# Turning x of expert tiles 8 to 30 by DMA transposes of 16-bit planes instead of on TensorE

## The edit

For tiles 8 to 30 TensorE no longer turns x. VectorE splits `x_row` into two planes of 16-bit halves (`split_x`, one buffer, at the end of its work on tile t-3), the SP queue turns them in one DMA transpose, and ScalarE joins the turned planes in `h_row`, copies them to the PSUM bank and casts the high part. One more tile (7) is peeled from the loops. The ring of gathered tiles has 6 buffers instead of 7, and `xT_halves` takes the space; tile 24 is gathered and stored before the loop, and in the SP queue the store of tile t+4 and the load of its row stand ahead of the transposes of h of tile t.

```diff
-RING = 7
+RING = 6
...
-LOOPED = BY_PE + 2
+LOOPED = BY_PE + 3
+X_BY_PE = LOOPED
...
+            x_halves = x_first[:, F // DM, :].bitcast(U16).rearrange("p (half f) -> p half f", half=2)
+            xT_halves = sb("xT_halves", [P, 2, 2, DM], U16, where=room)
...
+            for t in range(FIRST + RING, 2 * NT + 1):
                 store_tile(t)
...
+            def load_next_row(t):
+
+                if t - ROWS < X_BY_PE:
+                    sp.wait_ge(x_turned, t - ROWS + 1)
+                else:
+                    sp.wait_ge(x_split, t - ROWS - X_BY_PE + 1)
                 load_row(t)
-            for t in range(TILES - FIRST, TILES - 1):
+
+            def turn_x_halves(t):
+
+                sp.wait_ge(x_split, t - X_BY_PE + 1)
+                if t - 2 >= X_BY_PE:
+                    sp.wait_ge(x_joined, 2 * (t - 2 - X_BY_PE) + 1)
+                sp.dma_start_transpose(xT_halves[:, t % 2].rearrange("p a (c m) -> p (a c) m", m=P), x_halves.rearrange("p a f -> p (a f)")).then_inc(x_halves_turned, 16)
+
+            for t in range(FIRST + ROWS, X_BY_PE):
+                load_next_row(t)
+            turn_halves(BY_PE)
+            load_next_row(X_BY_PE)
+            turn_halves(BY_PE + 1)
+            load_next_row(X_BY_PE + 1)
+            turn_x_halves(X_BY_PE)
+            load_next_row(X_BY_PE + 2)
+            turn_halves(BY_PE + 2)
+            load_next_row(X_BY_PE + 3)
+            turn_x_halves(X_BY_PE + 1)
+            turn_x_halves(X_BY_PE + 2)
+            for t in range(LOOPED, TILES - 1):
+                if t + 4 < TILES:
+                    if t + 4 > 2 * NT:
+                        store_tile(t + 4)
+                    load_next_row(t + 4)
                 turn_halves(t)
+                if t + 3 < TILES:
+                    turn_x_halves(t + 3)
```

GpSimd gathers one tile more in each of its earlier groups. On ScalarE, with `at` counting the uses:

```diff
+            def xT_of_halves(t, odd):
+
+                at = (t - X_BY_PE) * 2
+                act.wait_ge(x_halves_turned, 16 * (t - X_BY_PE + 1))
+                nc.scalar.copy(row_words[:, 0], xT_halves[:, odd]).then_inc(x_joined, 1)
+                act.wait_ge(xT_lo_ready, t)
+                act.wait_ge(x_joined, at + 1)
+                nc.scalar.copy(xT_bank, h_row[:, 0:DM]).then_inc(x_joined, 1)
+                act.wait_ge(h_done, t + 1)
+                act.wait_ge(x_joined, at + 2)
+                nc.scalar.copy(xT_hi[:].rearrange("p c m -> p (c m)"), xT_bank).then_inc(xT_hi_ready, 1)
+
             def tile(t, odd):
                 halve(t)
-                xT_out(t + 1)
+                if is_later(t + 1, X_BY_PE):
+                    xT_of_halves(t + 1, 1 - odd)
+                else:
+                    xT_out(t + 1)
                 hT_of_halves(t - 1, 1 - odd)
...
+            store_row(BY_PE - 1)
+            tile(BY_PE + 2, BY_PE % 2)
+            with act.Fori(0, (TILES - 3 - LOOPED) // 2) as j:
...
```

On VectorE:

```diff
+            def split_x(t, half, uses):
+
+                dve.wait_ge(x_row_loaded[half], 16 * uses)
+                if is_later(t, X_BY_PE + 1):
+                    dve.wait_ge(x_halves_turned, 16 * (t - X_BY_PE))
+                nc.vector.tensor_copy(x_halves, x_row[:, half, :].bitcast(U16).rearrange("p (f half) -> p half f", half=2)).then_inc(x_split, 1)
...
-            with dve.Fori(0, (TILES - 2 - LOOPED) // 2) as j:
+            split_x(X_BY_PE, *row_of(X_BY_PE))
+            y_out(BY_PE - 1)
+            tile(BY_PE + 2, BY_PE % 2)
+            split_x(X_BY_PE + 1, *row_of(X_BY_PE + 1))
+            split_x(X_BY_PE + 2, *row_of(X_BY_PE + 2))
+            assert (TILES - 3 - LOOPED) % 2 == 0 and ROWS == 2
+            with dve.Fori(0, (TILES - 3 - LOOPED) // 2) as j:
                 for i in range(2):
                     t = j * 2 + (LOOPED + i)
+                    half, uses = row_of(LOOPED + i + 3)
                     y_out(t - 3)
                     tile(t, (LOOPED + i) % 2)
-            y_out(TILES - 5)
-            tile(TILES - 2, TILES % 2)
+                    split_x(t + 3, half, j + uses)
+            for t in range(TILES - 3, TILES - 1):
+                y_out(t - 3)
+                tile(t, t % 2)
```

On TensorE:

```diff
-            def tile(t, odd, half, uses):
+            def tile(t, odd):
 
                 older, newer = weights_of(t - 2), weights_of(t)
                 first_of(t, newer)
-                turn_x(t + 1, half, uses)
                 second_of(t - 2, odd, older, free_after=t - 3)
 
             pe.wait_ge(tables_done, TABLE)
@@ -1643,12 +1709,12 @@
                 first_of(BY_PE + part, newer)
                 turn_x(BY_PE + part + 1, *row_of(BY_PE + part + 1))
                 second_of(BY_PE - 1, (BY_PE - 1) % 2, older, (part,), free_after=BY_PE - 2)
-            assert (TILES - 2 - LOOPED) % ROWS == 0 and ROWS == 2
-            with pe.Fori(0, (TILES - 2 - LOOPED) // ROWS) as j:
-                for i in range(ROWS):
-                    half, uses = row_of(LOOPED + i + 1)
-                    tile(ROWS * j + LOOPED + i, (LOOPED + i) % 2, half, j + uses)
-            tile(TILES - 2, TILES % 2, *row_of(TILES - 1))
+            tile(BY_PE + 2, BY_PE % 2)
+            with pe.Fori(0, (TILES - 3 - LOOPED) // 2) as j:
+                for i in range(2):
+                    tile(2 * j + LOOPED + i, (LOOPED + i) % 2)
+            for t in range(TILES - 3, TILES - 1):
+                tile(t, t % 2)
```

More of the change, by code:

```diff
@@ L191, in build @@
             h_halves = sb("h_halves", [P, 2, 2, BANK], U16, where=room)
+            even_hT_halves = sb("even_hT_halves", [P, 2, 2, BANK], U16, where=room)
             y_row = sb("y_row", [P, DM], where=room)
-            even_hT_halves = sb("even_hT_halves", [P, 2, 2, BANK], U16, where=room)
             odd_hT_halves = x_first[:, 0:F // DM, :].rearrange("p r d -> p (r d)").bitcast(U16).rearrange("p (b half f) -> p b half f", b=2, half=2)
             hT_halves_of = [even_hT_halves, odd_hT_halves]
+            x_halves = x_first[:, F // DM, :].bitcast(U16).rearrange("p (half f) -> p half f", half=2)
+            xT_halves = sb("xT_halves", [P, 2, 2, DM], U16, where=room)
         with ExitStack() as room:
@@ L242, in build @@
         h_half_done = sem("h_half_done"); halved = [sem(f"halved{i}") for i in range(2)]; halves_turned = [sem(f"halves_turned{i}") for i in range(2)]; joined = [sem(f"joined{i}") for i in range(2)]
-        h_joined = sem("h_joined"); hT_hi_ready = sem("hT_hi_ready"); hT_lo_ready = sem("hT_lo_ready")
+        h_joined = sem("h_joined"); x_split = sem("x_split"); x_halves_turned = sem("x_halves_turned"); x_joined = sem("x_joined"); hT_hi_ready = sem("hT_hi_ready"); hT_lo_ready = sem("hT_lo_ready")
         y_ready = sem("y_ready"); y_stored = sem("y_stored")
@@ L454, in _ @@
                 load_row(t)
-            for t in range(FIRST + RING, 2 * NT):
+            for t in range(FIRST + RING, 2 * NT + 1):
                 store_tile(t)
[L457 to L462, removed]
-                load_row(t)
-            for t in range(TILES - FIRST, TILES - 1):
+            def load_next_row(t):
[3 more added lines that the diff above has]
+                    sp.wait_ge(x_split, t - ROWS - X_BY_PE + 1)
+                load_row(t)
+            def turn_x_halves(t):
[20 more added lines that the diff above has]
+                    load_next_row(t + 4)
                 turn_halves(t)
+                if t + 3 < TILES:
+                    turn_x_halves(t + 3)
             for t in range(TILES - 3, TILES):
@@ L673, in _ @@
                 fetch(source_of(2), c)
-            gather_tiles(FIRST + 2 * RING, 2 * NT)
+            gather_tiles(FIRST + 2 * RING, 2 * NT + 1)
             pool.wait_ge(second_lo, len(SECOND))
@@ L678, in _ @@
             load_weights(source_of(2), 2, source_of(3))
-            gather_tiles(2 * NT, 2 * NT + 3)
+            gather_tiles(2 * NT + 1, 2 * NT + 4)
             load_weights(source_of(3), 3, source_of(4))
-            gather_tiles(2 * NT + 3, TILES)
+            gather_tiles(2 * NT + 4, TILES)
             for e in range(4, E):
@@ L898, in _ @@
             tile(BY_PE + 1, (BY_PE + 1) % 2)
-            with act.Fori(0, (TILES - 2 - LOOPED) // 2) as j:
+            store_row(BY_PE - 1)
+            tile(BY_PE + 2, BY_PE % 2)
+            with act.Fori(0, (TILES - 3 - LOOPED) // 2) as j:
                 for i in range(2):
@@ L903, in _ @@
                     tile(t, (LOOPED + i) % 2)
-            store_row(TILES - 5)
-            tile(TILES - 2, TILES % 2)
+            for t in range(TILES - 3, TILES - 1):
+                store_row(t - 3)
+                tile(t, t % 2)
             store_row(TILES - 4)
@@ L1191, in xT_out, with row_of @@
                 lo_part(xT_lo, xT_bank, xT_hi).then_inc(xT_lo_ready, 1)
+            def split_x(t, half, uses):
[3 more added lines that the diff above has]
+                nc.vector.tensor_copy(x_halves, x_row[:, half, :].bitcast(U16).rearrange("p (f half) -> p half f", half=2)).then_inc(x_split, 1)
+            def row_of(t):
+                return (t - FIRST) % ROWS, (t - FIRST) // ROWS + 1
```

## What the kernel has to compute

```python
N, D, E, F = (1536, 512, 8, 1024)
for e in range(E):
    for k in range(2):
        mask = top2[:, k] == e
        ...
        h = np.maximum(x[mask] @ w1[e], 0.0)
        out[mask] += top2_w[mask, k, None] * (h @ w2[e])
```

## Where the time went without the edit

| | before |
|---|---|
| time, median of 3 | 748.91 us |
| profiled execution: time / span | 750.08 / 748.3 us |
| TensorE busy | 731.3 us (98%) |
| ScalarE, VectorE, GpSimd busy | 44%, 38%, 48% |
| chain that ended last: share of PE / DMA | 88% / 5% |
| 215 to 455 us: DMA busy share by transposes and other hardware queues of SP (q1) | 34.4% |
| 186 to 200 and 200 to 215 us: DMA share | 0.96, 1.02 |
| DMA transposes of h, issue to landing, min / median / max | 2.8 / 4.4 / 8.4 us |
| TensorE's wait for a row of x (tile 5, at 164.07 us) | 2.00 us |

### Its profile

The page is one execution under the profiler, slowest core; times in us unless marked ns, Lnnn a source line. Parts: engine busy times, 40 slices in busy tenths (PEclk is TensorE's granted clock), DMA queues, the critical chain, the costliest instruction groups (busy, mean ns, idle before and its releaser), DMA issues.

```text
span 748.3 us, 13152 instructions
## 1 busy us (share of the span) xinstructions
PE 731.3 (98%) x4307; PEld 596.1 (80%) x4308; DVE 287.8 (38%) x640; ACT 330.1 (44%) x518; POOL 358.2 (48%) x306
## 2 busy tenths in 40 slices
PE   8899999989999999999999999999999999999998
PEld 7677767878888888888788887888888888888886
DVE  5777571213333333333332332464433233332223
ACT  4788752122665565564564655262222222212221
POOL 8598826599999984949859914201120011000000
PEclk9999999999999999999999999999999999999999
DMA  9999746997989874757868734440121000010001
GB/s 185 233 249 254 235 143 213 362 314 190 208 256 234 221 217 133 215 157 196 217 177 227 208 84 132 166 154 14 44 56 58 1 28 28 0 56 0 1 0 57
DMA packets 129080, 110.75 MB, mean 148 GB/s; under 512 B 97800, under 2 KB 101040, under 8 KB 129008
## 3 DMA queue, kind: packets, MB, share of 16 engines
q1 hardware_dynamic: 111008, 58.71, 31.3%
q0 software_dynamic: 12464, 43.79, 19.3%
q10 hardware_dynamic: 5568, 7.72, 2.9%
HBM read 75.24 MB, written 23.59 MB: 132 GB/s over the span
## 4 chain that ended last, share of the span: by engine, by line
PE 88%; DMA 5%; DVE 2%; ACT 2%; issue 1%; POOL 1%; ACTq 0%; SPq 0%; POOLq 0%; DVEq 0%
PE p L1561 39%; PE p L1680 6%; PE p L1682 6%; PE p L1681 6%; PE p L1695 6%; PE p L1697 6%; PE p L1696 6%; DMA x_ring<-x_tokens,token_of 3%; PE p L1361 2%; DMA x_by_tile<-x_ring 2%; PE p L1546 2%; PE p L1381 1%; PE p L1350 1%; PE p L1452 1%; DMA x_row<-x_by_tile 1%
## 5 line engine op out<-in xcount | busy, mean ns | idle before, releaser
L607 POOL TENSOR_TENSOR w_lo<-stage,w_hi 128x1024 fp32r<-128x1024 f32 x56 | 134.9, 2410 | 1.6
L696 POOL DMA_INDIRECT y_pick<-y_by_tile,slots x20 | 19.1, 955 | 167.3 <-PE p L1667 140.0
L1561 PE MATMUL p<-w_hi,xT_hi 128*128 x240 | 94.6, 394 | 0.6 <-DVE xT_lo L1168 0.4
L1561 PE MATMUL p<-w_lo,xT_hi 128*128 x240 | 93.6, 390 | 0.0
L1561 PE MATMUL p<-w_hi,xT_lo 128*128 x240 | 93.5, 389 | 0.0
L924 ACT COPY f_h<-p 128x512 f32<-128x512 f32 x48 | 28.2, 588 | 143.3 <-PE p L1682 143.3
L600 POOL TENSOR_SCALAR w_hi<-stage 128x1024 fp32r<-128x1024 f32 x56 | 59.1, 1056 | 42.9 <-PE p L1561 41.9
L1242 DVE SCALAR_TENSOR_TENSOR f_h<-p,f_h 128x512 f32<-128x512 f32 x48 | 33.1, 691 | 119.9 <-ACT f_h L924 119.9
L1680 PE MATMUL p<-f_xT_hi,w_hi 128*128 (+2 forms) x200 | 77.2, 386 | 0.8 <-DVE f_xT_lo L1234 0.8
L1681 PE MATMUL p<-f_xT_lo,w_hi 128*128 (+2 forms) x200 | 76.2, 381 | 0.0
L1682 PE MATMUL p<-f_xT_hi,w_lo 128*128 (+2 forms) x200 | 76.2, 381 | 0.0
(11 more groups left out here) (248 smaller groups left out, 1457.2 us busy)
## 6 DMA issues: line engine op xcount, KB each, us to landing
stage<-in_moe_w POOLq DMA_DIRECT2D x48, 512.0 KB, 4.8
w_land<-in_moe_w SPq DMA_DIRECT2D x16, 512.0 KB, 6.4
x_by_tile<-x_ring SPq DMA_DIRECT2D x28, 256.0 KB, 5.2
x_row<-x_by_tile SPq DMA_DIRECT2D x28, 256.0 KB, 3.9
y_by_tile<-y_row ACTq DMA_DIRECT2D x28, 256.0 KB, 2.8
x_tokens<-x_out SPq DMA_DIRECT2D x12, 256.0 KB, 6.2
v_win<-in_v SPq DMA_DIRECT2D x6, 384.0 KB, 5.9
out<-f_y SPq DMA_DIRECT2D x9, 256.0 KB, 2.0
```

What stands on the lines that cost most here:

```text
L607: pool.tensor_tensor(w_lo[:, par, cols], stage[:, c % STAGES, :], w_hi[:, par, cols].bitcast(F32), ALU.subtract).then_inc(lo_split, 1)
L1561: last = nc.tensor.matmul(bank, a, w, start=(c == 0 and i == 0), stop=(c == left_hi.shape[1] - 1 and i == 2))
```

## On the chip

New time over old: 1.0508, so slower.

| | before | after |
|---|---|---|
| time, median | 748.68 us (747.72 to 749.01, 4 runs) | 786.11 us (781.76 to 792.39, 4 runs) |
| ratio | | 1.0508, 95% interval 1.0425 to 1.0592 |
| profiled execution: time / span | 750.08 / 748.3 us | 781.76 / 779.9 us |
| TensorE busy | 731.3 us (98%) | 731.1 us (94%) |
| ScalarE busy, VectorE busy | 330.1, 287.8 us | 372.7, 321.7 us |

What follows compares the result with a forecast made beforehand. TensorE bounds the tile stage before; after, the ScalarE-VectorE loop at 11.85 us a tile exceeds TensorE's 10.9. The sum was 748.9 + 10 (steady tiles) + 6 (start) = 765 us, range 751 to 773.

Steps and rivals of the forecast that it cites:

- the loop: ScalarE and VectorE, from one xT_hi cast to the next: 11.85 us a tile with the new work, above TensorE's 10.9.
- The sum: Whole kernel: 748.9 us before, plus 10 and 6 us, gives 765 us after small returns at the end.
- the steady tiles: About 20 tiles in the tile stage, each 0.5 us slower than before: +10 us.
- the start: First turned x: y of tile 5 behind tile 10's split, tile 9's turn and its split: estimated 6 us.
- TensorE's gain: Tile stage: 23 turns of x taken off TensorE, worth at most 0.46 us each, 10.6 us.
- Tile 5: Before the new way of turning x begins: the smaller ring may delay this tile by 1 us.

Runs made afterwards that it cites:

- the last run: Changed kernel with the split behind the copy of y, the first two splits and turns of x earlier, and h turned before late stores and row loads: 750.21 us.

## Looking back

### Why the prediction had the direction and the loop, and missed the size

The prediction was 765 us, in a range of 751 to 773; the kernel takes 786.11 us. Slower was right, and the range was too low. The sum had 10 us for the steady tiles and 6 us for the start. Between the two traces the steady and late tiles cost 12.0 us, the start of the new way 16.9 us and the tiles ahead of it, with the late row of tile 5, 4.9 us, less 2.2 us outside the tiles: 31.6 us.

**The main cause.** VectorE's split of x stands in front of its copy of y, on which ScalarE and TensorE both wait. With the split moved behind that copy, and nothing else, the kernel took 766.24 us, 20 us less. With the first two splits and turns moved earlier as well it took 754.49 us, and with the turning of h put back ahead of the late stores and row loads 750.21 us, no longer measurably slower than before (ratio 1.0025, interval 0.9990 to 1.0060). These three changes of order give back 36 of the 37 us. In the trace of the last one what TensorE saves by turning no x (6.2 us from tile 9 to 23, 1.9 us behind) is set against what is left at the start (5.2 us up to tile 7, 7.2 us from tile 7 to 9). All 23 DMA transposes of x were still there, so crowded DMA engines are not the main cause.

**TensorE's gain, at most 0.46 us a tile: right.** With the three orders changed the casts of tiles 9 to 23 come 153.7 / 14 = 10.98 us apart, against 159.9 / 14 = 11.42 us before, 0.44 us less.

**The loop, 11.85 us a tile: right in its mean, wrong in its parts.** The time once round from one cast of xT_hi to the next, over ScalarE and VectorE, was put at 11.85 us with 1.2 us for the split. Measured were 168.5 / 14 = 12.04 us. The join took 1.37 us and the copy 0.59 us. The split was sized by VectorE's copy of h, which reads PSUM and takes 1.22 us always. This one reads and writes SBUF, and took 0.68 us where GpSimd was idle and up to 3.14 us where GpSimd split weights: 1.52 us in the mean of 23. The predicted 10 us for the loop were 8.6 + 3.4 = 12.0 us.

The Trainium skill, SBUF — State Buffer, section "Who interferes with whom", states that a copy of VectorE in a two-port mode shares ports with GpSimd, as does a VectorE instruction with two SBUF inputs beside a GpSimd instruction that reads SBUF, and that whoever issues first gets the shared pair for its whole instruction while the other is fully blocked. The trace agrees that GpSimd's instructions hold up the split: 0.68 us alone and 3.11 us beside GpSimd, and, written with two operands, 1.22 us alone and up to 3.43 us, where I had expected it to be spared. It does not agree on who goes first. The split at 316.81 ended 0.54 us behind a second instruction of GpSimd that had started 1.51 us after it, and with the split moved one that started 0.28 us ahead of GpSimd's, by the profile's times, took 4.25 us while GpSimd's took the usual 2.41 us.

**The start, 6 us: this is the step that failed most.** It was put as an estimate of 6 us on top of one loop, with some waiting for the first turned x in it. The casts of tiles 7 and 9 lay 16.9 us further apart than before. The chain was the one named (the copy of y of tile 5 behind the split of tile 10, behind the turn of tile 9, behind its split), but its size was one estimate and no sum of its parts: the two splits took 2.69 and 2.29 us, both beside GpSimd, and the wait for the turn between them was 5.70 us. TensorE waited 3.07 us for x of tile 8 and 9.06 us for y of tile 5, and ran at a mean granted clock of 0.89 between 200 and 260 us, that is, partly at its level of 1.2 GHz, where it had held 1.00 (2.4 GHz) before the change. The prediction had no term for that. By the rows 17 products behind the two waits started 0.43 us apart and not 0.23, about 3.4 us of TensorE's time, which is the most that the clock can have cost there. Moving the first splits and turns earlier took this stretch from 35.2 to 23.1 us and the time from 766.24 to 754.49 us. With the same order and h turned first, another trace had 27.3 us there, with a wait of 5.30 us for the first turned x at full DMA engines, so some of this price varies from one execution to the next.

**Tile 5, 1 us for the smaller ring: too small, and not in the sum.** The row of tile 5 was asked for 2.4 us later, TensorE waited 5.66 us instead of 2.00 us, and the stretch up to tile 7 grew by 4.9 us. The kernel before with only the ring of 6 rose to 755.38 us. Its trace shows less of a wait (2.34 us) and a lower clock: 0.86 from 162 to 174 us, behind that wait, and 0.83 from 90 to 100 us, ahead of the expert tiles, where the kernel before had 1.00 in both. Of ten executions of that kernel the two at a mean clock of 1.000 took 748.5 and 749.0 us, no more than the kernel before, and the eight at 0.993 to 0.995 took 754.5 to 759.4 us. So that kernel lost time only where the clock fell; how much of it is due to the wait for tile 5 is not shown.

**Late stores: a term that the sum did not have.** Behind a store of a late tile the load of its row waits for the landing, about 5 us, and holds the turning of h behind it in the queue. In the changed kernel one step, from tile 25 to 26, took 13.88 us for it (a wait of 5.2 us of ScalarE for the turned h), where the split had been short; once the loop was shorter, putting the turning of h first was worth 4.3 us by the medians and 4.7 us from tile 23 to 30 in the traces.

**What stays open.** The trace after accounts for 31.6 us; the medians differ by 37.4 us. The profiled execution was the fastest of four. The other three had a mean clock of 0.980 to 0.987 against 0.989 in the profiled one, and took 1 to 11 us more; where their clock fell was not recorded. Moving ScalarE's issue of the y store behind its cast of x gave 10 us (776.01 us) where 23 were expected, and its steps of 13 us in some tiles are not fully explained.

### What to carry to other kernels

Where two engines feed each other once per tile, add up the shortest time round the loop, from cast to cast, and compare it with the bottleneck's time per tile: here 2.7 us of slack met 3.2 us of new work and 0.46 us less on TensorE. New work belongs behind the handoff that others wait for, not in front of it; moving one split from in front of the copy of y to behind it was worth 20 us here. Price an SBUF-to-SBUF operation of VectorE from a row in which GpSimd works. Add up the start of a new pipeline by itself, step by step, with the landings of a stretch in which the DMA engines are full: the turns of x landed after 5.9 us in the median and 8.0 us at most in the changed kernel, and after 11.7 us once in the last run.

### What the runs showed of the hardware that was not expected

- The same 128x1024 16-bit copy of VectorE from SBUF to SBUF took 0.68 to 3.14 us, and up to 4.25 us with the split moved, by what GpSimd did; copies of that size from PSUM stayed at 1.21 to 1.23 us. Each of the 13 long copies in the changed kernel ended 0.54 to 0.56 us behind the end of a `w_hi` instruction of GpSimd, also where that had started later than the copy.
- In the kernel with only the ring of 6, a wait of TensorE of 2.34 us ahead of tile 5 was followed by a granted clock of 0.86 over 12 us; one of 2.00 us in the kernel before was not. These are two traces; in the first the clock was also 0.83 over 10 us ahead of the expert tiles. Ten executions of that kernel parted by their mean clock, 748.5 and 749.0 us at 1.000 and 754.5 to 759.4 us at 0.993 to 0.995. A stretch at 1.00 is at the level of 2.4 GHz throughout; a mean of 0.86 has a part at 1.2 GHz in it.
